# Linear attention and two gated feed-forward layers on one core: earlier weight splits for the first block, another GpSimd order, later input transposes, and a norm factor without its add

## The diff under test

ScalarE casts weight slices 0, 1 and 2 in the prologue, after the transposed copies of units 4, 6 and 8, where it cast slices 0 and 1 at units 7 and 9 and slice 2 beside step 0. VectorE forms the odd slices' w_lo at step n - 1 where it did so at step n, and slice 1's after the last prologue work. GpSimd's queue up to chunk 4 is written out in another order: scale(2), which prepares the decayed r and k of chunk 2, stands ahead of the first norm factor and of finish_bonus(1), and the even splits 2 to 10 stand between the chunk work elsewhere than before. The transposes of a normalised chunk, with their copies, move from two positions after the chunk's end to three, and in the prologue VectorE normalises one unit earlier. The norm factor's add of the epsilon is replaced by a constant 385th column, which the sum of squares takes in, so the factor is one operation instead of two.

```diff
--- before.py
+++ after.py
@@ -75,8 +75,9 @@
         zero = sb("zero", [P, 1])
         bonus = sb("bonus", [P, 2, DM])
         dots = sb("dots", [P, H])
-        y = sb("y", [P, DM])
-        junk = sb("junk", [P, DM], mybir.dt.bfloat16)
+        y_eps = sb("y_eps", [P, DM + 1])
+        y = y_eps[:, 0:DM]
+        junk = sb("junk", [P, DM + 1], mybir.dt.bfloat16)
         stat = sb("stat", [P, 5])
         flag = sb("flag", [1, 1], mybir.dt.int32)
         cst = sb("cst", [P, 2 * P])
@@ -140,7 +141,6 @@
         state_done = sem("state_done")
         y_done = sem("y_done")
         square_done = sem("square_done")
-        mean_done = sem("mean_done")
         rstd_done = sem("rstd_done")
         xs_done = sem("xs_done")
         xs_turned = sem("xs_turned")
@@ -192,7 +192,7 @@
             return chunk_after(outputs_at(at))
 
         def input_at(at):
-            return chunk_ended_at(at - 2)
+            return chunk_ended_at(at - 3)
 
         def chunk_begun_at(at):
             a = outputs_at(at)
@@ -200,7 +200,7 @@
 
         def slice_at(at):
 
-            return (at + 4) // 3 if at % 3 == 2 and 2 <= (at + 4) // 3 < NF else None
+            return (at + 4) // 3 if at % 3 == 2 and 3 <= (at + 4) // 3 < NF else None
 
         def block_of(c):
             return max(j for j in range(NB1) if FIRST[j] <= c * P)
@@ -407,7 +407,8 @@
             pool.memset(kT[:, :, :, :], 0.0).then_inc(pads_done, 1)
             pool.memset(stat[:, 3:4], -0.5).then_inc(pads_done, 1)
             pool.memset(stat[:, 4:5], EPS).then_inc(pads_done, 1)
-            pool.wait_ge(pads_done, 6)
+            pool.memset(y_eps[:, DM:DM + 1], (EPS * DM) ** 0.5).then_inc(pads_done, 1)
+            pool.wait_ge(pads_done, 7)
 
             def scale_first():
                 _, kk, _ = raw_of(0)
@@ -447,9 +448,7 @@
                 pool.wait_ge(square_done, c + 1)
                 if c >= 1:
                     pool.wait_ge(xs_done, c)
-                pool.tensor_tensor(stat[:, 1:2], stat[:, 0:1], stat[:, 4:5], ALU.add).then_inc(mean_done, 1)
-                pool.wait_ge(mean_done, c + 1)
-                pool.tensor_tensor(stat[:, 2:3], stat[:, 1:2], stat[:, 3:4], ALU.pow).then_inc(rstd_done, 1)
+                pool.tensor_tensor(stat[:, 1:2], stat[:, 0:1], stat[:, 3:4], ALU.pow).then_inc(rstd_done, 1)
 
             def split_weights(m):
                 pool.wait_ge(whi_done, m + 1)
@@ -468,21 +467,32 @@
             finish_bonus(0)
             start_bonus(1)
             split_weights(0)
+            scale(2)
             norm_factor(0)
             finish_bonus(1)
-            scale(2)
+            split_weights(2)
+            norm_factor(1)
             start_bonus(2)
-            norm_factor(1)
-            for c in range(2, NC):
-                if c > 2:
-                    start_bonus(c)
-                if c == 4:
-                    split_weights(8)
+            finish_bonus(2)
+            scale(3)
+            norm_factor(2)
+            split_weights(4)
+            start_bonus(3)
+            finish_bonus(3)
+            scale(4)
+            split_weights(6)
+            norm_factor(3)
+            start_bonus(4)
+            split_weights(8)
+            finish_bonus(4)
+            scale(5)
+            split_weights(10)
+            norm_factor(4)
+            for c in range(5, NC):
+                start_bonus(c)
                 if c < NC - 1:
                     scale(c + 1)
                 finish_bonus(c)
-                for m in ((2,), (4, 6), (10,))[c - 2] if c <= 4 else ():
-                    split_weights(m)
                 norm_factor(c)
             for m in range(NF, 2 * NF):
                 split_weights(m)
@@ -513,7 +523,7 @@
 
             def mean_square(c):
                 act.wait_ge(y_done, c + 1)
-                act.activation(junk[:, :], y[:, :], ACT.Square, scale=DM ** -0.5,
+                act.activation(junk[:, :], y_eps[:, :], ACT.Square, scale=DM ** -0.5,
                                accum_out=stat[:, 0:1]).then_inc(square_done, 1)
 
             def input_hi_attention(c):
@@ -575,7 +585,7 @@
                 if at < 3 * NF and slice_at(at) is not None:
                     split_weights(slice_at(at))
 
-            act.wait_ge(pads_done, 6)
+            act.wait_ge(pads_done, 7)
             act.activation(junk[:, 0:1], stat[:, 4:5], ACT.Sigmoid)
             act.wait_ge(fac_turned, 1)
             act.copy(heads(r_fac[:, :]), ps_g[:, :].rearrange("p (h d) -> p h d", h=H)[:, :, 0:D]).then_inc(fac_r, 1)
@@ -587,8 +597,8 @@
                     mean_square(a // PAIRS)
                 if a == 6:
                     input_hi_attention(0)
-                if q in (7, 9):
-                    split_weights((q - 7) // 2)
+                if q in (4, 6, 8):
+                    split_weights(q // 2 - 2)
             input_hi_attention(1)
             for n in range(N1):
                 beside(3 * n)
...
...
@@ -714,7 +724,7 @@
 
             def normalise(c):
                 dve.wait_ge(rstd_done, c + 1)
-                dve.scalar_tensor_tensor(y[:, :], y[:, :], stat[:, 2:3], g_all[:, :],
+                dve.scalar_tensor_tensor(y[:, :], y[:, :], stat[:, 1:2], g_all[:, :],
                                          ALU.mult, ALU.mult).then_inc(xs_done, 1)
 
             def input_lo(c):
@@ -845,21 +855,21 @@
                 update_state(a)
                 if a % PAIRS == 0 and a < 2 * PAIRS:
                     head_sums(a // PAIRS)
-                if a % PAIRS == 1 and a >= PAIRS:
+                if a % PAIRS == 0 and a >= PAIRS:
                     normalise(a // PAIRS - 1)
                 if a == 6:
                     input_lo(0)
                 if a % PAIRS == 3:
                     add_bonus(a // PAIRS)
-            split_weights(1)
             input_lo(1)
             head_sums(2)
+            split_weights(1)
             for n in range(N1):
                 beside(3 * n)
                 if n >= 1:
                     hidden_lo(n - 1)
-                if 3 <= n < NF and n % 2 == 1:
-                    split_weights(n)
+                if 2 <= n < NF and n % 2 == 0:
+                    split_weights(n + 1)
                 beside(3 * n + 1)
                 silu(n)
                 beside(3 * n + 2)
...
```

More of the change, by code:

```diff
@@ L628, in _ @@
                     act.wait_ge(g_chunk_in, 16 * i + 16)
-                    act.activation(junk[:, :], y[:, :], ACT.Square, scale=DM ** -0.5,
+                    act.activation(junk[:, 0:DM], y[:, :], ACT.Square, scale=DM ** -0.5,
                                    accum_out=stat[:, 0:1]).then_inc(g_square, 1)
@@ L690, in update_state @@
                 elif a < PAIRS:
-                    dve.wait_ge(pads_done, 6)
+                    dve.wait_ge(pads_done, 7)
                 for e in range(2):
@@ L1026, in _ @@
             pe.wait_ge(r0_done, 1)
-            pe.wait_ge(pads_done, 6)
+            pe.wait_ge(pads_done, 7)
             for q in range(LEAD + 2):
```

## The program it belongs to

```python
def _attn_ref(r, k, v, w, u):                      # (B, H, S, D) = (4, 8, 768, 48)
    state = zeros((B, H, D, D))
    for t in range(S):
        kt, vt, rt = k[:, :, t], v[:, :, t], r[:, :, t]
        cur = einsum('bhd,bhe->bhde', u[None] * kt, vt)
        y[:, :, t] = einsum('bhd,bhde->bhe', rt, state + cur)
        state = w[None, :, :, None] * state + einsum('bhd,bhe->bhde', kt, vt)
    return y

def _moe_ref(x, w_gate, w_val, w_out, rms_g):      # x: 3072 x 384, d_ff = 1536
    xn = x / sqrt(mean(x * x, axis=-1, keepdims=True) + 1e-06) * rms_g
    g = xn @ w_gate
    return (g / (1 + exp(-g)) * (xn @ w_val)) @ w_out

def _moe2_ref(x, w_gate, w_val, w_out):
    return (1 / (1 + exp(-(x @ w_gate))) * (x @ w_val)) @ w_out

def reference(...):                                # float32 throughout
    y = _attn_ref(r, k, v, w, u)                   # -> (3072 tokens, 384)
    return _moe2_ref(_moe_ref(y, ...), ...)
```

## Where the time went without the edit

| | us |
|---|---|
| median of 3 runs | 1133.62 (1130.5 to 1136.29) |
| the profiled execution, its own time | 1136.1 |
| its span in the profile | 1134.3 |
| TensorE matmuls busy | 1085.8 (96% of the span) |
| VectorE / ScalarE / GpSimd busy | 445.1 / 329.8 / 213.6 |

### Profiler output for the unedited kernel

The page is one execution under the profiler, slowest core; times in us unless marked ns, Lnnn a source line. Parts: engine busy times, 40 slices in busy tenths (PEclk is TensorE's granted clock), DMA queues, the critical chain, the costliest instruction groups (busy, mean ns, idle before and its releaser), DMA issues.

```text
span 1134.3 us, 14875 instructions
## 1 busy us (share of the span) xinstructions
PE 1085.8 (96%) x5866; PEld 970.1 (86%) x5866; DVE 445.1 (39%) x843; ACT 329.8 (29%) x762; POOL 213.6 (19%) x215
## 2 busy tenths in 40 slices
PE   8776799999999999999999999999999999999998
PEld 8676699999988888888888888888888888888887
DVE  4455535566455545555543332221222222221221
ACT  3233233233333233323333333222122122221212
POOL 3533213222322222322210552001001000010000
PEclk9888799999999999999999999999999999999999
DMA  6223121021021111103003233010010010000000
GB/s 159 70 62 102 25 56 22 1 64 35 9 63 23 21 49 33 32 1 70 1 1 98 86 103 105 1 45 11 1 56 1 1 56 1 29 1 1 29 1 30
DMA packets 106874, 43.99 MB, mean 39 GB/s; under 512 B 76849, under 2 KB 102962, under 8 KB 106802
## 3 DMA queue, kind: packets, MB, share of 16 engines
q1 hardware_dynamic: 106802, 43.01, 14.6%
HBM read 33.56 MB, written 9.44 MB: 38 GB/s over the span
## 4 chain that ended last, share of the span: by engine, by line
PE 91%; DVE 5%; POOL 1%; issue 1%; ACT 1%; DMA 0%; SPq 0%; DVEq 0%; POOLq 0%; ACTq 0%
PE acc L1000 22%; PE ps_v L944 20%; PE ps_g L944 19%; PE ps_x L944 7%; PE ps_t L944 6%; PE ps_t L902 4%; PE ps_y L1000 3%; PE ps_y L924 3%; PE ps_y L927 2%; PE ps_y L920 1%; DVE y L717 1%; PE ps_x L936 1%; PE ps_t L896 1%; PE ps_t L897 1%; DVE w_lo L729 1%
## 5 line engine op out<-in xcount | busy, mean ns | idle before, releaser
L545 ACT CAST h_hi<-hid 128x512 fp32r<-128x512 f32 (+2 forms) x156 | 91.7, 588 | 309.7 <-DVE hid L744 308.5
L944 PE MATMUL ps_g<-x_hi,w_hi 128*128 128x512 f32 (+2 forms) x360 | 140.2, 390 | 19.6 <-DVE w_lo L729 16.0
L744 DVE TENSOR_TENSOR hid<-ps_v,hid 128x512 f32<-128x512 f32 (+2 forms) x120 | 76.1, 634 | 166.7 <-PE ps_v L944 166.0
L944 PE MATMUL ps_v<-x_hi,w_hi 128*128 128x512 f32 (+2 forms) x360 | 140.7, 391 | 0.0
L749 DVE TENSOR_TENSOR h_lo<-hid,h_hi 128x512 fp32r<-128x512 f32 (+2 forms) x156 | 113.2, 726 | 66.6 <-ACT h_hi L545 66.0
L944 PE MATMUL ps_g<-x_hi,w_lo 128*128 128x512 f32 (+2 forms) x360 | 135.0, 375 | 0.0
L944 PE MATMUL ps_g<-x_lo,w_hi 128*128 128x512 f32 (+2 forms) x360 | 134.8, 374 | 0.0
L944 PE MATMUL ps_v<-x_lo,w_hi 128*128 128x512 f32 (+2 forms) x360 | 134.6, 374 | 0.0
L944 PE MATMUL ps_v<-x_hi,w_lo 128*128 128x512 f32 (+2 forms) x360 | 134.6, 374 | 0.0
L539 ACT ACTIVATE hid<-ps_g 128x512 f32<-128x512 f32 (+2 forms) x120 | 66.9, 557 | 155.8 <-PE ps_g L944 155.8
L511 ACT COPY kT<-ps_t 64x128 f32<-64x128 f32 x182 | 47.2, 259 | 193.1 <-PE ps_t L897 191.7
(11 more groups left out here) (136 smaller groups left out, 2046.8 us busy)
## 6 DMA issues: line engine op xcount, KB each, us to landing
raw<-in_r SPq DMA_DIRECT2D x24, 192.0 KB, 2.9
raw<-in_k SPq DMA_DIRECT2D x24, 192.0 KB, 3.5
raw<-in_v SPq DMA_DIRECT2D x24, 192.0 KB, 3.8
y_stage<-y SPq DMA_DIRECT2D x6, 768.0 KB, 6.2
stage<-in_moe_w_gate SPq DMA_DIRECT2D x20, 192.0 KB, 2.6
stage<-in_moe_w_val SPq DMA_DIRECT2D x20, 192.0 KB, 2.9
stage<-in_moe_w_out SPq DMA_DIRECT2D x20, 192.0 KB, 3.4
out<-raw SPq DMA_DIRECT2D x5, 768.0 KB, 4.0
```

What stands on the lines that cost most here:

```text
L545: act.copy(h_hi[:, n % 2, 0:tokens(n)], hid[:, n % 2, 0:tokens(n)]).then_inc(hhi_done, 1)
L744: dve.tensor_tensor(hid[:, n % 2, 0:tokens(n)], src[:, 0:tokens(n)], hid[:, n % 2, 0:tokens(n)], ALU.mult).then_inc(hid_done, 1)
L944: last = pe.matmul(out_ap, lhs, rhs, start=(done == 0), stop=(done == total - 1))
```

## Forecast, written ahead of the run

TensorE was taken to bound the kernel, busy 1085.8 of 1134.3 us. Waits of 38.4 us less a 9 us allowance left about 29 us; with 7 us from the clock, 36 us together, giving 1097 us, between 1086 and 1110 us.

## Measured

The edit saved 3.7% of the run time.

The changed kernel takes 1091.94 us (median of four executions; 1091.59 to 1093.07) against 1134.24 us (also of four) before, a ratio of 0.9632 with a 95% interval of 0.9606 to 0.9659: 42.3 us, or 3.7%, faster. The profiled execution took 1091.98 us, its span 1090.1 us.

A forecast was written before the change was run, and what follows sets the result against it.

The forecast's parts named there:

- The step on waits: TensorE's waits at places the change touches, 38.4 us in all, mostly go; 9 us allowed for new waits leaves about 29 us.
- The 9 us: Allowance for new TensorE waits, from VectorE operations stretched beside moved GpSimd splits and low parts closer to gates at block ends.
- The reason given for part of it: At the end of 512-token blocks the last chunk's low part comes closer to the next gate; within the 9 us.
- The term that was mis-sized: Granted clock 0.79 at the prologue's end, 0.86 in the first block: 15 us at most, 7 us counted.
- The way to the other side: Earlier casts and splits hold up the prologue, VectorE is stretched, waits return: 1130 us; chance 0.04 within 0.5%, 0.02 slower.

## Looking back

### Why the prediction was right

I had forecast 1097 us (1086 to 1110); the kernel took 1091.94 us, 42.3 us below the kernel before. The forecast gain was 36 us, added up from 29 us less waiting of TensorE and 7 us from its clock.

**The main cause.** In the kernel before, TensorE stood in front of a gate product waiting for VectorE to form the low part of an odd weight slice, which VectorE's queue had in that very step (16.0 us in five waits); behind four of these five gaps its clock fell to half speed. With only these odd splits put back to their own step, the changed kernel took 1116.5 us, 24.6 us more: 20.5 us of waits for the slices, and a mean clock of 0.83 over the 62 us from 48 us on, in the first block, where it is 1.00. That part alone is more than half of the gain.

**The other parts.** With the prologue put back as it was, 8.9 us were lost: one wait of 5.8 us for chunk 2's scaled keys and a clock of 0.83 behind it. With the input transposes back at two positions after a chunk's end, 7.7 us were lost: eight waits, 10.9 us, for the normalised chunk, less what other waits then gave back. With the norm factor's add put back, 2.1 us, which is not told apart from nothing. The four differences sum to 43.3 us, and the whole change is worth 42.3 us. They leave little for the new places of the later even splits, if the parts don't work on one another; that was not tried. None of the four runs brought back the wait of 3.4 us for GpSimd's low part of an even slice, so which edit removed that one stays open.

**The step on waits was right in size, its exactness in part luck.** The prediction took 38.4 us of waits off and gave 9 us back for new ones, 29 us net. TensorE's idle time fell from 48.5 to 19.5 us, by 29.0 us: 37.0 us of those waits went, and its other waits grew by 7.5 us, from 4.6 to 12.1 us. The 9 us was an allowance whose size no row gave, and the kernel before varies by some microseconds (1130.5 to 1136.3 us). The reason given for part of it was wrong: no wait came up at block ends for the input's low part. The largest that came was 4.3 us for masked scores. A likely reason, not tested, is that VectorE has as much work in a first block that is 28 us shorter, and that its operations are still stretched beside GpSimd's splits (2.69 us in place of 0.42 us).

**The term that was mis-sized is the clock.** The prediction had worked out 15 us at most from the granted clock of two stretches and counted 7 us of it, as most gaps would be gone, which does not give half. TensorE's busy time fell by 15.2 us, as much as the whole of it: over the 120 us from 28 us on, which held the gaps before, the granted clock went from 0.83 to 1.00. Nor was 15 us a true upper bound, as it left out 20 to 35 us (0.87) and 135 to 160 us (0.86) of the kernel before, which both run at 1.00 in the changed kernel. The waits that stayed in the 120 us, up to 1.4 us long, cost no clock; of the ten longer ones that are gone, 1.7 to 6.0 us, eight were followed by half speed and two (2.9 and 1.8 us) were not. That the gaps were the cause, and not something else that came with the change, the kernel before shows: with 112 useless matmuls put into ten of its gaps, and its waits left in place, its clock over the same 120 us was 1.00 too, and its time went from 1134.7 to 1121.5 us.

**The way to the other side did not come.** The prediction's strongest way to no gain had the earlier casts and splits holding up the prologue's units, and each wait returning as another, for masked scores or hidden low parts. The prologue's matmuls ran without a gap from 20 to 35 us (15.00 us busy of 15.00), where they had been busy for 9.07 us before. VectorE was stretched as feared, and the waits that the prediction named did come, but small: 4.3 us for masked scores and 0.7 us for hidden low parts; no wait of TensorE for VectorE was longer than 1.4 us.

### What to carry to other kernels

Price a wait of TensorE twice, once by its length and once by the slow matmuls behind it, by reading the granted clock and the same matmul's duration before and after the gap; here the second price was half of the first (15.2 against 29.0 us). When an engine works through a fixed queue, put what another engine needs at the start of a step into the step before, and check that its source was ready by then. To find out what the clock alone costs, fill the gaps with useless matmuls into a bank that is about to be overwritten and leave the waits as they are.

### What the runs showed of the hardware

Short gaps cost TensorE its clock even in a kernel where it is 96% busy: with ten gaps of 1.7 to 6.0 us within 120 us the granted clock was 0.83 there, and with the gaps filled it was 1.00. Length alone did not settle which gap did: behind one of 1.73 us the clock fell to 0.58 over the stretch from 72 to 76 us, and behind one of 2.90 us it stayed at 1.00.

That useless matmuls in the gaps make a kernel faster by 13.3 us of 1134.7 us, with no wait removed, was just beyond what I had expected (5 to 13 us). By an estimate from the fillers' records, the real matmuls took about 18 us less, and only about 4 us of that was lost: gaps and fillers together took about 52 us where the gaps had been 48.5 us. That faster matmuls let the other engines start earlier too would explain it; the gate of step 4 did start 7 us earlier, behind a GpSimd split that was 7 us earlier.
